# Attention ahead of an expert layer: per-head scores on half of the array, one copy of k, copies out of PSUM in order

**Profiler page.** One profiled execution on the slowest core, in us unless ns is written; L12 is line 12 of the kernel. 1 busy time (PEld: TensorE's weight loads), 2 busy tenths in 40 slices (PEclk: granted clock), 3 DMA queues, 4 the chain that ended last, 5 costly groups with the idle time before them and its releaser, 6 DMA issues. The chain is left out here.

```text
span 2079.5 us, 29859 instructions
## 1 busy us (share of the span) xinstructions
PE 2037.2 (98%) x10611; PEld 1841.7 (89%) x10611; DVE 1430.5 (69%) x2456; ACT 931.8 (45%) x1708; POOL 1163.4 (56%) x1519
## 2 busy tenths in 40 slices
PE   6889999999999999999999999999999999999999
PEld 5878999999999999999999998999999999998988
DVE  3664776666666776666666778776666666678876
ACT  5884334333333333333333377533333333477775
POOL 2344665545545565555555657675555554557653
PEclk8997999999999999999999999999999999999999
DMA  7431222212222222222212222322221222222221
GB/s 149 91 76 43 70 62 72 71 62 71 71 62 72 71 61 62 81 61 63 80 61 63 80 61 61 96 77 62 70 73 61 71 72 61 72 67 66 92 71 52
DMA packets 159555, 147.69 MB, mean 71 GB/s; under 512 B 64688, under 2 KB 126384, under 8 KB 159408
## 3 DMA queue, kind: packets, MB, share of 16 engines
q1 hardware_dynamic: 159408, 145.79, 24.3%
HBM read 141.05 MB, written 4.72 MB: 70 GB/s over the span
## 5 line engine op out<-in xcount | busy, mean ns | idle before, releaser
L486 POOL TENSOR_TENSOR w_lo<-w_raw,w_hi 128x256 fp32r<-128x256 f32 x480 | 354.1, 768 | 752.3 <-ACT w_hi L822 752.3
L1088 DVE SCALAR_TENSOR_TENSOR acc<-psum,prob_eps,acc 128x512 f32<-128x512 f32 x516 | 386.9, 750 | 276.0 <-PE psum L695 270.1
L693 PE MATMUL psum<-w_hi,h_hi 128*128 128x512 f32 x1440 | 563.2, 391 | 0.6 <-issue 0.6
L695 PE MATMUL psum<-w_hi,h_lo 128*128 128x512 f32 x1440 | 563.4, 391 | 0.0
L694 PE MATMUL psum<-w_lo,h_hi 128*128 128x512 f32 x1440 | 561.4, 390 | 0.0
L634 PE MATMUL psum<-x_hi_a,w_hi 128*128 128x384 f32 x1296 | 439.2, 339 | 4.1 <-DVE c L1055 3.4
L637 PE MATMUL psum<-x_hi_a,w_lo 128*128 128x384 f32 x1296 | 439.0, 339 | 0.0
L636 PE MATMUL psum<-x_lo_a,w_hi 128*128 128x384 f32 x1296 | 437.6, 338 | 0.0
L479 POOL TENSOR_TENSOR w_lo<-s_tmp,w_hi 128x256 fp32r<-128x256 f32 x480 | 358.3, 777 | 0.0
L695 PEld LDWEIGHTS psum<-w_hi,h_lo 128*128 128x128 f32 x1440 | 270.3, 188 | 58.0
L693 PEld LDWEIGHTS psum<-w_hi,h_hi 128*128 128x128 f32 x1440 | 270.3, 188 | 43.9 <-issue 0.9
(11 more groups left out here) (115 smaller groups left out, 2800.5 us busy)
## 6 DMA issues: line engine op xcount, KB each, us to landing
w_raw<-in_moe_w_dram SPq DMA_DIRECT2D x192, 512.0 KB, 3.6
w_raw<-in_moe_w_in_dram SPq DMA_DIRECT2D x24, 512.0 KB, 3.4
w_raw<-in_moe_w_out_dram SPq DMA_DIRECT2D x24, 512.0 KB, 3.7
v_l<-in_v_dram SPq DMA_DIRECT2D x24, 128.0 KB, 3.5
out_dram<-acc SPq DMA_DIRECT2D x2, 1536.0 KB, 6.8
raw_l_q<-in_q_dram SPq DMA_DIRECT2D x16, 144.0 KB, 3.3
raw_l_k<-in_k_dram SPq DMA_DIRECT2D x16, 144.0 KB, 3.6
raw_s_q<-in_q_dram SPq DMA_DIRECT2D x16, 144.0 KB
```

The lines of the kernel that those rows point to most:

```text
L486: pool.tensor_tensor(w2_lo[n % 2][piece], w2_raw[piece], w2_hi[n % 2][piece].bitcast(f32), ALU.subtract).then_inc(w2_lo_s, 1)
L693: pe.matmul(dst, h_hi[:, i, kk, js], w2_hi[s][:, i, :], start=(i == 0), stop=False)
L695: mm = pe.matmul(dst, h_lo[:, i, kk, js], w2_hi[s][:, i, :], start=False, stop=(i == 1))
L1088: ins = dve.scalar_tensor_tensor(a, y, 1.0 if bare else gate_of(n, j), a, ALU.mult, ALU.add)
```

**Old kernel.**

| | before |
|---|---|
| median of 3 runs | 2070.46 us (2066.57 to 2079.49) |
| profiled execution | 2081.29 us, span 2079.5 us |
| TensorE busy | 2037.2 us (98%) |
| VectorE busy | 1430.5 us (69%) |
| ScalarE busy | 931.8 us (45%) |
| GpSimd busy | 1163.4 us (56%) |
| mean granted clock of TensorE | 0.988 of full |

**Task.**

```python
mask_local = (rel >= 0) & (rel < stride)            # stride = 32, rel = query - key
mask_strided = (rel >= 0) & (pos[None, :] % stride == pos[:, None] % stride)
scores = scale * np.matmul(q, k.transpose(0, 1, 3, 2))
scores = np.where(masks, scores, -1e9)
attn = np.exp(scores - scores.max(-1))
attn = attn / (attn.sum(-1) + 1e-09)
x = np.matmul(attn, v)                              # (4, 8, 576, 64) -> x: (2304, 512)
P = softmax-like gate of x @ w_gate, 8 rounds of row and column scaling
out = sum over 8 experts e of P[:, e] * (relu(x @ w1[e]) @ w2[e])      # 512 -> 1024 -> 512
out = elu(out @ w_in) @ w_out                       # 512 -> 2048 -> 512
```

**Change tried.** The scores of a head are a matmul of their own over its 64 rows, with heads 0 and 2 in the first PSUM bank of the score and heads 1 and 3 in the second; the order in which the matmuls are issued alternates between the two halves of the rows. k is copied once, 128 rows at a time, without zeros. The transposes write PSUM in the order in which the columns are used, so that the copy reads it in order, and the two context halves go out in one copy. Both score banks belong to one group, so the scores of a group wait for the mask of the group before. Local q and k come in two loads a tensor instead of four.

```diff
--- before.py
+++ after.py
@@ -146,7 +146,7 @@
             v_l = sb("v_l", [P, L_TILES, NH, D + 1], f32, att)
             v_s = sb("v_s", [P, S_TILES, NH, D + 1], f32, att)
             qT = [sb(f"qT_{kind}", [P, NH // 2, S], f32, att) for kind in "ls"]
-            kT = [sb(f"kT_{kind}", [P, NH // 2, 2, S], f32, att) for kind in "ls"]
+            kT = [sb(f"kT_{kind}", [P, NH // 2, S], f32, att) for kind in "ls"]
             score = [sb(f"score{s}", [P, NH, P], f32, att) for s in range(4)]
             probT = [sb(f"probT{s}", [P, NH, P], f32, att) for s in range(2)]
             ctx_n = [sb(f"ctx_n{s}", [P, NH, D], f32, att) for s in range(2)]
@@ -178,8 +178,12 @@
         SC, PT, CX, XT, FILL = 0, 2, 3, 4, 5
         W, X, Z, Y, AUX = 0, 1, 2, 3, 7
 
+        HEADS = (0, 2, 1, 3)
         def score_ps(g):
-            return bank(SC + g % 2).rearrange("p (h w) -> p h w", h=NH)
+            return bank(SC, 2).rearrange("p (h w) -> p h w", h=NH)
 
         def x_op(n, o):
             s = (7 * PHASE[n] + o) % XSLOTS
@@ -362,10 +366,18 @@
                 wait(sp, filled, (b - 1) * (2 * FILLS) + FILLS * (kind + 1) if b else 0)
                 raw, run = ((raw_l, L_RUN), (raw_s, S_RUN))[kind]
                 for n, src in enumerate((q, k)):
-                    view = src.rearrange("b h (p j) d -> p j b h d", j=run)
-                    for h in range(NH):
-                        sp.dma_start(raw[n][:, :, h * D:(h + 1) * D],
-                                     view[:, :, b, kind * NH + h, :]).then_inc(qk_in[kind][n], 16)
+                    if kind == 0:
+                        tokens = src.rearrange("b h (f p j) d -> f p j b h d", f=2, j=run // 2)
+                        for f in range(2):
+                            sp.dma_start(raw[n][:, f * (run // 2):(f + 1) * (run // 2), :]
+                                         .rearrange("p j (h d) -> p j h d", h=NH),
+                                         tokens[f, :, :, b, 0:NH, :]).then_inc(qk_in[kind][n], 16)
+                    else:
+                        tokens = src.rearrange("b h (p j) d -> p j b h d", j=run)
+                        for h in range(NH):
+                            sp.dma_start(raw[n][:, :, h * D:(h + 1) * D],
+                                         tokens[:, :, b, NH + h, :]).then_inc(qk_in[kind][n], 16)
 
             def load_v_local(b):
                 view = v.rearrange("b h s d -> s b h d")
@@ -415,8 +427,6 @@
 
         @block.gpsimd
         def _(pool):
-            for m in (kT[0], kT[1]):
-                pool.memset(m[:, :, :, :], 0.0).then_inc(pads_made, 1)
             for m in (v_l, v_s):
                 pool.memset(m[:, :, :, D:D + 1], 1.0).then_inc(pads_made, 1)
             pool.memset(ones[:, :], 1.0).then_inc(ones_made, 1)
@@ -508,46 +518,49 @@
                     for t in early_t(v_):
                         make_t(PHASE[v_] + 1, t)
 
-        def fill_copies(kind, f):
+        def fill_views(kind, f):
             which, pair, half = f // 4, (f // 2) % 2, f % 2
             src = bank(FILL + f % 2)[:, 0:FILL_COLS]
-            if which == 0:
-                pieces = [(qT[kind][:, pair, :], src)]
-            else:
-                pieces = [(kT[kind][o * D:(o + 1) * D, pair, o, :], src[o * D:(o + 1) * D, :]) for o in range(2)]
-            for dst, piece in pieces:
-                if kind == 0:
-                    n = L_RUN // 2
-                    yield (dst.rearrange("p (c j) -> p j c", j=L_RUN)[:, half * n:(half + 1) * n, :],
-                           piece.rearrange("p (j c) -> p j c", j=n))
-                else:
-                    n = S_RUN // 2
-                    yield (dst.rearrange("p (a j m) -> p j m a", j=S_RUN, m=PER_RES)[:, half * n:(half + 1) * n, :, :],
-                           piece.rearrange("p (j m a) -> p j m a", j=n, a=RES_RUNS))
-
-        def x_copies(b, g):
+            dst = (qT, kT)[which][kind][:, pair, :]
+            if kind == 0:
+                return dst[:, half * FILL_COLS:(half + 1) * FILL_COLS], src
+            n = FILL_COLS // RES_RUNS
+            return (dst.rearrange("p (a c) -> p a c", a=RES_RUNS)[:, :, half * n:(half + 1) * n],
+                    src.rearrange("p (a c) -> p a c", a=RES_RUNS))
+        def fill_ps(kind, f, j):
+            src = bank(FILL + f % 2)[:, 0:FILL_COLS]
+            if kind == 0:
+                return src.rearrange("p (c j) -> p j c", j=L_RUN // 2)[:, j, :]
+            return src.rearrange("p (a j m) -> p j m a", a=RES_RUNS, m=PER_RES)[:, j, :, :]
+        def x_ps(g, c):
+            cols_c = bank(XT)[:, c * P:c * P + rows_of(g)]
+            return cols_c if g < L_TILES else cols_c.rearrange("p (m r) -> p r m", m=PER_RES)
+        def x_views(b, g):
             r = rows_of(g)
-            for c in range(2):
-                src = bank(XT)[:, c * P:c * P + r]
-                if g < L_TILES:
-                    yield xT[:, c, b * S + g * L_ROWS:b * S + g * L_ROWS + L_ROWS], src
-                else:
-                    r0, n_res = (g - L_TILES) * RES_TILE, r // PER_RES
-                    yield (xT[:, 2 + c, b * S:(b + 1) * S].rearrange("p (m r) -> p r m", r=STRIDE)[:, r0:r0 + n_res, :],
-                           src.rearrange("p (r m) -> p r m", m=PER_RES))
+            src = bank(XT)[:, 0:2 * P].rearrange("p (c w) -> p c w", c=2)[:, :, 0:r]
+            if g < L_TILES:
+                return xT[:, 0:2, b * S + g * L_ROWS:b * S + g * L_ROWS + L_ROWS], src
+            r0, n_res = (g - L_TILES) * RES_TILE, r // PER_RES
+            return (xT[:, 2:4, b * S:(b + 1) * S].rearrange("p c (m r) -> p c m r", r=STRIDE)[:, :, :, r0:r0 + n_res],
+                    src.rearrange("p c (m r) -> p c m r", m=PER_RES))
 
         @block.tensor
         def _(pe):
             def fill(b, kind, f):
                 which, pair, half = f // 4, (f // 2) % 2, f % 2
                 if f % (FILLS // 2) == 0:
-                    pe.wait_ge(qk_in[kind][which], (NH * 16) * (b + 1))
+                    pe.wait_ge(qk_in[kind][which], (2, NH)[kind] * 16 * (b + 1))
                 raw, run, rows = ((raw_l, L_RUN, L_ROWS), (raw_s, S_RUN, S_PART))[kind]
                 wait(pe, fill_out, b * (2 * FILLS) + FILLS * kind + f - 1)
                 for j in range(run // 2):
                     jj = half * (run // 2) + j
-                    mm = pe.transpose(bank(FILL + f % 2)[:, j * rows:(j + 1) * rows],
-                                      raw[which][:, jj, 2 * pair * D:(2 * pair + 2) * D],
+                    mm = pe.transpose(fill_ps(kind, f, j), raw[which][:, jj, 2 * pair * D:(2 * pair + 2) * D],
                                       ident[0:rows, 0:rows])
                 mm.then_inc(filled, 1)
 
@@ -561,12 +574,14 @@
                 kind = int(g >= L_TILES)
                 if g == 0 or g == L_TILES:
                     pe.wait_ge(fill_out, b * (2 * FILLS) + FILLS * (kind + 1))
-                wait(pe, masked, b * GROUPS + g - (1 if g else 0))
+                wait(pe, masked, b * GROUPS + g)
                 q0, k0 = cols(g)
                 r, w = rows_of(g), keys_of(g)
-                for pair in range(NH // 2):
-                    mm = pe.matmul(score_ps(g)[0:r, 2 * pair:2 * pair + 2, 0:w], qT[kind][:, pair, q0:q0 + r],
-                                   kT[kind][:, pair, :, k0:k0 + w], start=True, stop=True)
+                for i in (0, 2, 1, 3):
+                    pair, o = divmod(HEADS[i], 2)
+                    rows = slice(o * D, (o + 1) * D)
+                    mm = pe.matmul(score_ps(g)[0:r, i, 0:w], qT[kind][rows, pair, q0:q0 + r],
+                                   kT[kind][rows, pair, k0:k0 + w], start=True, stop=True)
                 mm.then_inc(scored, 1)
 
             def transpose_exps(b, g):
@@ -587,9 +602,9 @@
                 pe.wait_ge(prob_out, n + 1)
                 wait(pe, ctx_out, n)
                 r, w = rows_of(g), keys_of(g)
-                for h in range(NH):
+                for i, h in enumerate(HEADS):
                     vv = v_l[0:w, g, h, :] if kind == 0 else v_s[0:w, g - L_TILES, h, :]
-                    mm = pe.matmul(bank(CX)[0:r, h * (D + 1):(h + 1) * (D + 1)], probT[g % 2][0:w, h, 0:r], vv,
+                    mm = pe.matmul(bank(CX)[0:r, h * (D + 1):(h + 1) * (D + 1)], probT[g % 2][0:w, i, 0:r], vv,
                                    start=True, stop=True)
                 mm.then_inc(ctxed, 1)
 
@@ -599,8 +614,7 @@
                 wait(pe, x_done, n)
                 r = rows_of(g)
                 for c in range(2):
-                    mm = pe.transpose(bank(XT)[:, c * P:c * P + r], ctx_n[g % 2][0:r, 2 * c:2 * c + 2, :],
-                                      ident[0:r, 0:r])
+                    mm = pe.transpose(x_ps(g, c), ctx_n[g % 2][0:r, 2 * c:2 * c + 2, :], ident[0:r, 0:r])
                 mm.then_inc(ctx_t, 1)
 
             def logit(tt, batch):
@@ -704,7 +718,7 @@
                 mm.then_inc(y_t, 1)
 
             pe.wait_ge(ident_in, 16)
```

(11 more changed lines are left out.)

**Predicted.** ScalarE and TensorE were taken to share the bound for about 163 us, then TensorE alone. Batches 15 us, start and first load 5, last batch 3 made 23 us, less a little for clock: 2048 us, range 2034 to 2065.

**Outcome.** The kernel now needs 1.8% more time.

| | before | after |
|---|---|---|
| median | 2068.91 us (2066.57 to 2079.49, 4 runs) | 2105.35 us (2099.55 to 2121.78, 4 runs) |
| ratio | 1 | 1.018, 95% interval 1.0148 to 1.0213 |
| profiled execution, span | 2079.5 us | 2120.0 us |
| TensorE busy | 2037.2 us | 2093.7 us |
| ScalarE busy | 931.8 us | 894.1 us |

The change makes the kernel about 36 us slower; 2048 us had been forecast. The ranges of the two kernels do not touch.

A forecast was written before the change was run, and what follows sets the result against it.

The forecast's parts named there:

- Half as many k copies: ScalarE's k copies: 64 pieces of about 0.68 us become 32, taking about 21 us from ScalarE; new copies about 0.45 us.
- A step with k fills: Attention step whose two fills are of k: ScalarE becomes shorter than TensorE, so it falls from 4.0 to about 2.6 us.
- Scores on both halves at once: Score matmuls on two halves of TensorE's array: if they overlap, a few us more than the k steps' some 20.
- The strongest rival: Score blocks: no overlap, twice the weight loads, lost second buffer add about 0.5 us in 44 steps; 2092 us; over 1% slower: 0.05.
- a little: TensorE's clock: slightly lower after waits for loads, taken off the 23 us gain without a figure of its own.
- The whole change gives 23 us: Whole kernel: two to three batches at 6 us make 15, start and first load 5, last batch 3.
- 28 had been forecast: Batch period in the attention: 25 us of work waits for loads coming about every 28 us, against 34 before.
- the 4 us that the shorter queue was to bring in the first batch: Load queue: four local loads fewer a batch return about 2.7 us, worth some 4 us in the first batch.

**Why the prediction was wrong.**

Main cause: the score matmuls on 64 of the 128 rows of the array leave TensorE at its 1.2 GHz level through nearly all of the attention, and all its other matmuls there slow down with it. With the scores put back on all rows, with the double-buffered banks and the two-piece copy of k that belong to them, and everything else of the change kept, the kernel took 2057.96 us in place of 2105.35: the half-array scores cost 47.4 us, and what was kept gained 12.5 us against the 2070.41 of the kernel before. With the half-array scores and their single pair of banks alone in the kernel before it took 2121.01 us, 50.6 more. The eight matmuls of the multiplication by v, not touched by the change, took 1.44 us in place of 0.82; 37 of 44 such blocks took their 1.2 GHz time in the profiled execution, where 8 did before and 1 with full-row scores.

- Half as many k copies, and all copies in order at 0.45 us instead of about 0.70, give back some 37 us of ScalarE's time by these figures: right. ScalarE fell from 931.8 to 894.1 us busy; copies of 128x288 took 0.41 us. In the stretch from 88 to 122 us, after the change ScalarE was busy for 11.69 of 34 us, before for 29.37.
- A step with k fills falls from 4.0 to about 2.6 us once ScalarE no longer holds it up: this is the step that failed. After the change it took 4.36 us, because TensorE's instructions in it, not ScalarE's copies, were then the bound, and at 1.2 GHz they take 4.36 us without any wait. The forecast had TensorE keep the pace that it had at 2.4 GHz and put what the half-array scores do to its clock at nothing. What it said of the copies was sound: with full-row scores and TensorE at 2.4 GHz the same step took 2.82 us, though k was still copied in two pieces.
- Scores on both halves at once, if they overlap, give a few us more: they do get shorter, 1.17 us against 1.95 at 1.2 GHz and 0.68 against 1.05 at 2.4 GHz, and that was the costly part. What had been counted as a small gain decided the outcome with the other sign.
- The strongest rival had the half-array matmuls not overlap, so that twice the weight loads and the lost second score buffer bring 2092 us: nearer to the measured 2105 than the forecast, but by luck, for its mechanism was wrong. The block got shorter in spite of twice the loads, and the wait for the single pair of banks was 1.6 us in all, 2.3 us where the clock was back at 2.4 GHz. The clock was named only as "a little" after waits; but TensorE was at 1.2 GHz while it was busy for 34.00 of 34 us between 88 and 122 us, with no wait at all. That the kernel gets slower by over 1% had been given a chance of 0.05.
- The whole change gives 23 us: what is left of it with full-row scores gave 12.5 us (ratio 0.9932, interval 0.9906 to 0.9957), with k still copied in two pieces, as these scores need. A batch went from 36.3 to 32.2 us, where 28 had been forecast. And the 4 us that the shorter queue was to bring in the first batch did not come: TensorE waited for the second batch's q until 42.45 us of the span, before until 42.62. The queue was done with these loads 1.85 us sooner, but loads of 288 KB took longer to land than those of 144 KB (median 4.7 us against 3.3).

That the rows count, not only the time, rests on two kernels. With a useless matmul of 128 rows and 256 columns added to each step of the changed kernel (1.02 us at 1.2 GHz) the level rose at 26 us, no block was slow, and the time fell to 2065.46 us. With two such matmuls on 64 rows (1.84 us) every block stayed slow and the time rose to 2199.76. Both kernels start 3 us later than the changed one, so the later start is not what brings the level. The rows are not all, it seems: with one of the two full-row score matmuls left out, 11 blocks were slow and the time was 2074.22 us (2059.88 to 2082.81) instead of 2057.96, for less work. The Trainium skill, page "TensorE: Matmul & The Clock Gate", section "What's actually happening", lets the clock follow how busy TensorE has been; by the busy time of a profile, in which the ends of matmuls are modelled, the trace does not agree, since 34.00 us busy of 34 went with 1.2 GHz, and the measurement decides.

What stays open: whether the two halves working at the same time count otherwise than one half alone. The run meant for it, with the order of the four matmuls changed, left the length of the block at 1.18 us and so changed nothing that could be told apart; it took 2092.35 us, with five of ten runs at 2082 to 2085 us, below all four of the changed kernel, and five at 2100 to 2121. Whether that is the order or chance is not shown. It is not known either why the level rose in the changed kernel at about 174 us, in one place and not in others, nor what exactly the clock responds to: the runs show that added work on all rows brought the level and more added work on half of them did not.

**What to carry to other kernels.**

Before packing small matmuls onto part of the array, ask what the full-row matmuls that they replace do for the clock: here, making them narrower slowed down everything else in the stretch, and a matmul that met zeros on half of its rows was not waste. Carry durations from one kernel to its successor only together with the clock level at which they were read, and check the level by an instruction that the change leaves alone, because the granted clock can read 1.00 before its first recorded change. If a kernel gets slower while its engine gets busier and waits less, adding a full-array matmul that nobody reads is a quick test: here it cost 24 us of work, by an estimate from its rows at 2.4 GHz, and the kernel still got 39.9 us faster.

**What the runs showed of the hardware that I had not expected.**

- TensorE was busy without a gap at 1.2 GHz for more than 100 us (54 to 163 us of the span after the change), although nothing in it waited.
- Two float32 matmuls of 256 columns on 64 rows, one after the other on the same half, took 1.91 us at 1.2 GHz for four instructions, as much as the four of 256 columns on 128 rows (1.95 us): half the rows are not faster. Eight instructions of 128 columns spread over both halves, the same number of columns in all, took 1.17 us, and 1.18 in the order in which the two matmuls of one half follow each other.
- A float32 copy of 64x288 out of PSUM took ScalarE 404 ns read in order (in the kernel with full-row scores) and one of 128x288 took 410: read out of order they took 681 and 703 ns.
- Ahead of the first recorded change the granted clock of a trace reads 1.00 whatever the level: with the two added matmuls on 64 rows it read so until the first recorded rise, at 302.5 us, while the blocks by v took their 1.2 GHz time.
